# Sums of weight and token blocks on VectorE, and the third weight pair split later

## The edit

The four weight sums of each pair and the four token sums of each block are computed by VectorE, at other places of the program, and no longer by POOL. The splits of the third pair's weights (pieces 12 to 17), which began in the last pass of the first stage, all stand in the first block of the second stage, one after each of the row pairs 0 to 5 on VectorE. On ScalarE the copy `m_high` stands behind the third snapshot, and was behind the first. In the very last row pair the two output tiles between the products are put one place later.

```diff
-HI_AT = {3: (0,), ..., 13: (11,), 14: (12,), 15: (13,)}
+HI_AT = {3: (0,), ..., 13: (11,)}
 LO_AT = {i + 1: k for i, k in HI_AT.items()}
-TOKEN_SUM_AT = {2: 0, 3: 1, 4: 2, 5: 3}
-WEIGHT_SUM_AT = {**{1 + k: (0, k) for k in range(4)}, **{8 + k: (1, k) for k in range(4)}, **{13 + k: (2, k) for k in range(3)}}
-HI_LATE, LO_LATE = {1: 14, 2: 15, 3: 16, 4: 17}, {0: 13, 1: 14, 2: 15, 3: 16, 4: 17}
+WEIGHT_SUM_AT = {**{2 + k: (0, k) for k in range(4)}, **{8 + k: (1, k) for k in range(4)}}
+TOKEN_SUM_AT = {1: (0, 1), 2: (2,), 3: (3,)}
+X_LOW_AT = {6: (0,), 7: (1, 2), 12: (3,)}
+HI_LATE = {0: (12, 13), 1: (14,), 2: (15,), 3: (16,), 4: (17,)}
+LO_LATE = {0: (12,), 1: (13,), 2: (14,), 3: (15,), 4: (16,), 5: (17,)}
+SUM_LATE = {1: (0, 1), 3: (2, 3)}
...
 # POOL: weight_sum, token_sum and their calls are taken out
             with pool.Fori(0, STEPS - 1) as t:
-                for k in range(4):
-                    token_sum(t + 1, k)
                 pool.wait_ge(S["o_act"], 2 * t + 2)
...
 # ScalarE, second stage
-                            snapshot(t, s, fp, r, 0)
+                            for k in range(3):
+                                snapshot(t, s, fp, r, k)
                             if r == 0:
                                 m_high(m - 1, 1)
                             if r == 2:
                                 m_high(m, 0)
-                            for k in range(1, 4):
-                                snapshot(t, s, fp, r, k)
+                            snapshot(t, s, fp, r, 3)
...
 # VectorE: the same sums, with nc.vector.tensor_tensor
+            def token_sum(t, k):
+                if k == 0:
+                    dve.wait_ge(S["x2_loaded"], 16 * t + 16)
...
+                if k == 0:
+                    last = nc.vector.tensor_tensor(t1, b12, b11, ALU.subtract)
...
 # VectorE, last pass of the first stage, at the end of tile i
+                    for k in LO_AT.get(i, ()):
+                        low_piece(k)
+                    for k in TOKEN_SUM_AT.get(i, ()):
+                        token_sum(0, k)
+                    if i in WEIGHT_SUM_AT:
+                        weight_sum(*WEIGHT_SUM_AT[i])
+                    for part in X_LOW_AT.get(i, ()):
+                        split_low(0, 0, part)
...
 # VectorE, second stage, at the end of a row pair
+                        if first:
+                            for k in LO_LATE.get(3 * fp + r, ()):
+                                low_piece(k)
+                            for k in SUM_LATE.get(3 * fp + r, ()):
+                                weight_sum(2, k)
                         if not (isinstance(t, int) and t == STEPS - 1):
+                            if fp == 0:
+                                for k in ((0, 1), (2,), (3,))[r]:
+                                    token_sum(t + 1, k)
...
 # TensorE, in row_pair
+                final = isinstance(t, int) and t == STEPS - 1 and fp == FPAIRS - 1 and r == 2
...
-                fill(0)
+                if not final:
+                    fill(0)
...
-                fill(1)
+                fill(0 if final else 1)
...
-                fill(2)
+                fill(1 if final else 2)
```

More of the change, by code:

```diff
@@ L30 @@
 A11, A12, A22, K1, K2, S1, S2, OUT, _, S3, S4 = range(11)
-HI_AT = {3: (0,), 4: (1,), 5: (2,), 6: (3,), 7: (4,), 8: (5, 6), 9: (7,), 10: (8,), 11: (9,), 12: (10,), 13: (11,),
-         14: (12,), 15: (13,)}
+HI_AT = {3: (0,), 4: (1,), 5: (2,), 6: (3,), 7: (4,), 8: (5, 6), 9: (7,), 10: (8,), 11: (9,), 12: (10,), 13: (11,)}
 LO_AT = {i + 1: k for i, k in HI_AT.items()}
-TOKEN_SUM_AT = {2: 0, 3: 1, 4: 2, 5: 3}
-WEIGHT_SUM_AT = {**{1 + k: (0, k) for k in range(4)}, **{8 + k: (1, k) for k in range(4)}, **{13 + k: (2, k) for k in range(3)}}
-HI_LATE, LO_LATE = {1: 14, 2: 15, 3: 16, 4: 17}, {0: 13, 1: 14, 2: 15, 3: 16, 4: 17}
+WEIGHT_SUM_AT = {**{2 + k: (0, k) for k in range(4)}, **{8 + k: (1, k) for k in range(4)}}
[4 more added lines that the diff above has]
+SUM_LATE = {1: (0, 1), 3: (2, 3)}
 FILL = ((0, 0), (0, 1), (0, 2)), ((0, 3), (1, 0), (1, 1)), ((1, 2), (1, 3))
@@ L417, in g_low @@
                                         ALU.subtract).then_inc(S["glo_done"], 1)
[L419 to L463, removed]
             pool.wait_ge(S["qka_in0"], 32)
@@ L502, in step @@
                         mul_decay(*group)
[L503 to L507, removed]
             over_steps(step)
-            weight_sum(2, 3)
             with pool.Fori(0, STEPS - 1) as t:
-                for k in range(4):
-                    token_sum(t + 1, k)
                 pool.wait_ge(S["o_act"], 2 * t + 2)
@@ L784, in tokens @@
                                 m_high(m, 0)
-                            for k in range(1, 4):
-                                snapshot(t, s, fp, r, k)
+                            snapshot(t, s, fp, r, 3)
                         if r == 2 and fp == 0 and not first:
                             store_out(t - 1)
-                        if first and 3 * fp + r in HI_LATE:
-                            high_piece(HI_LATE[3 * fp + r])
+                        if first:
+                            for k in HI_LATE.get(3 * fp + r, ()):
+                                high_piece(k)
                         if fp == 1 and not (isinstance(t, int) and t == STEPS - 1):
@@ L1015, in _, with weight_sum @@
             mask_scores(1, 0)
+            def weight_sum(n, k):
+                if k == 0:
+                    dve.wait_ge(S["stage2_in0"], 16 * (n + 1))
+                    dve.wait_ge(S["stage2_in1"], 16 * (n + 1))
+                    if n == 0:
+                        low_ready(dve, TILES1 - 1)
+                if n:
+                    dve.wait_ge(S["blo_done"], PIECES * (n - 1) + (4 if k < 2 else 6))
+                a11, a21 = stage2[0][:, 0:GROUP], stage2[0][:, GROUP:]
+                a12, a22 = stage2[1][:, 0:GROUP], stage2[1][:, GROUP:]
+                s1, s2, s3, s4 = (sums[:, k * GROUP:(k + 1) * GROUP] for k in range(4))
+                if k == 0:
+                    last = nc.vector.tensor_tensor(s1, a21, a22, ALU.add)
+                if k == 1:
+                    dve.wait_ge(S["sum_done"], 4 * n + 1)
+                    last = nc.vector.tensor_tensor(s2, s1, a11, ALU.subtract)
+                if k == 2:
+                    last = nc.vector.tensor_tensor(s3, a11, a21, ALU.subtract)
+                if k == 3:
+                    dve.wait_ge(S["sum_done"], 4 * n + 2)
+                    last = nc.vector.tensor_tensor(s4, a12, s2, ALU.subtract)
+                last.then_inc(S["sum_done"], 1)
+            def token_sum(t, k):
+                if k == 0:
+                    dve.wait_ge(S["x2_loaded"], 16 * t + 16)
+                    if isinstance(t, int) and t == 0:
+                        dve.wait_ge(S["s_done"], UNITS * STEPS)
+                    wait(dve, "b_xlo", t)
+                b11, b12 = x2_in[:, 0, 0:HTOK], x2_in[:, 0, HTOK:TOK]
+                b21, b22 = x2_in[:, 1, 0:HTOK], x2_in[:, 1, HTOK:TOK]
+                t1, t2, t3, t4 = (x_sum[:, k] for k in range(4))
+                if k == 0:
+                    last = nc.vector.tensor_tensor(t1, b12, b11, ALU.subtract)
+                if k == 1:
+                    last = nc.vector.tensor_tensor(t3, b22, b12, ALU.subtract)
+                if k == 2:
+                    dve.wait_ge(S["x_sum"], 4 * t + 1)
+                    last = nc.vector.tensor_tensor(t2, b22, t1, ALU.subtract)
+                if k == 3:
+                    dve.wait_ge(S["x_sum"], 4 * t + 3)
+                    last = nc.vector.tensor_tensor(t4, b21, t2, ALU.subtract)
+                last.then_inc(S["x_sum"], 1)
             def split_low(t, s, part):
@@ L1075, in step @@
                         g_low(t - 1, half)
[L1076 to L1079, removed]
                     if attend:
+                        if ahead:
+                            scan(*nxt)
                         whole_turns(t, half)
@@ L1083, in step @@
                             fraction(t, half)
[L1084 to L1088, removed]
+                        if ahead and i:
+                            inverse(*nxt, (s + 1 + g // PAIRS) % 2)
+                        continue
+                    for k in LO_AT.get(i, ()):
[6 more added lines that the diff above has]
+                        split_low(0, 0, part)
                 if not half:
@@ L1143, in tokens @@
                             nc.vector.tensor_tensor(row_a, row_a, row_b, ALU.max).then_inc(S["m_max"], 1)
-                        if first and 3 * fp + r in LO_LATE:
-                            low_piece(LO_LATE[3 * fp + r])
+                        if first:
+                            for k in LO_LATE.get(3 * fp + r, ()):
+                                low_piece(k)
+                            for k in SUM_LATE.get(3 * fp + r, ()):
+                                weight_sum(2, k)
                         if not (isinstance(t, int) and t == STEPS - 1):
+                            if fp == 0:
```

(2 more changed lines are left out.)

## The program it belongs to

```
# q, k, v, alpha: (4, 8, 768, 48)
for t in range(S):
    state = alpha[:, :, t, :, None] * state + einsum('bhd,bhe->bhde', k[:, :, t], v[:, :, t])
    y[:, :, t] = einsum('bhd,bhde->bhe', q[:, :, t], state)
x = y.transpose(0, 2, 1, 3).reshape(3072, 384)
h = x @ w_in                              # 384 x 2048
x = (h * cos(h)) @ w_out                  # 2048 x 384
h = maximum(maximum(x @ w1, x @ w2), x @ w3)   # each 384 x 768
out = h @ w_out2                          # 768 x 384
```

## Baseline

| | |
|---|---|
| median of three runs | 899.19 us |
| profiled execution | 899.22 us |
| its span | 897.6 us |
| PE busy | 844.8 us (94%) |
| DVE busy | 621.0 us (69%) |
| ACT busy | 423.0 us (47%) |
| POOL busy | 257.1 us (29%) |

### One profiled run, no edit

One profiled execution on the slowest core, in us unless ns is written; L12 is line 12 of the kernel. 1 busy time (PEld: TensorE's weight loads), 2 busy tenths in 40 slices (PEclk: granted clock), 3 DMA queues, 4 the chain that ended last, 5 costly groups with the idle time before them and its releaser, 6 DMA issues.

```text
span 897.6 us, 15316 instructions
## 1 busy us (share of the span) xinstructions
PE 844.8 (94%) x5254; PEld 753.2 (84%) x5254; DVE 621.0 (69%) x1253; ACT 423.0 (47%) x911; POOL 257.1 (29%) x278
## 2 busy tenths in 40 slices
PE   3688899999999999999999999989999999999997
PEld 2588798888888888888888877779999999998997
DVE  8699798787778777777775457757456465556454
ACT  3575556544444444444444456545343434334342
POOL 6564353333323332333233255530010101001000
PEclk9799999999999999999999999999999999999999
DMA  9433113201320132013203002210101000100001
GB/s 246 124 109 60 42 47 71 77 19 39 71 66 18 38 74 65 13 41 74 66 15 119 1 36 69 73 71 1 37 36 36 37 36 35 35 0 35 1 36 36
DMA packets 13778, 47.24 MB, mean 53 GB/s; under 512 B 1968, under 2 KB 2480, under 8 KB 13712
## 3 DMA queue, kind: packets, MB, share of 16 engines
q1 hardware_dynamic: 12992, 42.47, 16.9%
q0 software_dynamic: 720, 3.93, 1.1%
HBM read 36.96 MB, written 9.44 MB: 52 GB/s over the span
## 4 chain that ended last, share of the span: by engine, by line
PE 39%; DVE 6%; issue 3%; ACT 2%; POOL 0%; DVEq 0%; ACTq 0%
PE h_ps L1294 4%; PE score L1294 3%; PE h_ps L1296 3%; PE h_ps L1295 3%; PE score L1296 3%; PE score L1295 3%; PE h_ps L1208 2%; PE h_ps L1210 2%; PE h_ps L1209 2%; DVE work L1143 2%; PE acc_pair L1208 1%; PE acc_pair L1210 1%; PE acc_pair L1209 1%; DVE work L1133 1%; DVE work L1139 1%
## 5 line engine op out<-in xcount | busy, mean ns | idle before, releaser
L409 POOL TENSOR_TENSOR work<-work 128x512 f32<-128x512 f32 x75 | 96.2, 1282 | 251.8 <-DVE work L977 251.8
L1208 PE MATMUL h_ps<-x_hi,w_hi 128*128 128x512 f32 (+1 forms) x336 | 130.9, 389 | 5.0 <-DVE work L963 2.5
L609 ACT ACTIVATE work<-work 128x512 f32<-128x512 f32 (+1 forms) x112 | 63.6, 568 | 139.1 <-POOL work L409 114.5
L1210 PE MATMUL h_ps<-x_lo,w_hi 128*128 128x512 f32 (+1 forms) x336 | 122.6, 365 | 0.0
L1209 PE MATMUL h_ps<-x_hi,w_lo 128*128 128x512 f32 (+1 forms) x336 | 122.3, 364 | 0.0
L963 DVE TENSOR_TENSOR work<-work,h_ps 128x512 f32<-128x512 f32 (+1 forms) x112 | 68.0, 608 | 76.9 <-ACT work L609 76.4
L1208 PE MATMUL acc_pair<-g_hi,w_hi 128*128 128x512 f32 (+1 forms) x224 | 83.7, 374 | 12.5 <-POOL g_lo L416 10.9
L593 ACT ACTIVATE work<-h_ps 128x512 f32<-128x512 f32 (+1 forms) x112 | 59.6, 532 | 68.8 <-PE h_ps L1210 68.4
L844 DVE RECIPROCAL inv_decay<-decay 112x128 f32<-112x128 f32 x96 | 90.2, 942 | 0.1
L616 ACT ACTIVATE g_hi<-work 128x512 fp32r<-128x512 f32 (+1 forms) x112 | 63.4, 566 | 43.7 <-DVE work L963 41.5
L1209 PE MATMUL acc_pair<-g_hi,w_lo 128*128 128x512 f32 (+1 forms) x224 | 81.4, 363 | 0.0
(11 more groups left out here) (191 smaller groups left out, 2373.0 us busy)
## 6 DMA issues: line engine op xcount, KB each, us to landing
raw<-qka SPq DMA_DIRECT2D x46, 288.0 KB, 4.7
v_pad<-val SPq DMA_DIRECT2D x24, 288.0 KB, 3.1
block_out<-x SPq DMA_DIRECT2D x6, 768.0 KB, 3.4
x_in<-block_out SPq DMA_DIRECT2D x6, 768.0 KB, 4.3
raw<-wb SPq DMA_DIRECT2D x12, 384.0 KB, 3.0
out<-raw POOLq DMA_DIRECT2D x5, 768.0 KB, 3.6
stage_own<-wa SPq DMA_DIRECT2D x6, 384.0 KB, 4.6
x<-wa SPq DMA_DIRECT2D x6, 384.0 KB, 4.4
```

Source lines behind the costliest of these rows:

```text
L409: nc.gpsimd.tensor_tensor(frac[:], turns[:], whole[:], ALU.subtract).then_inc(S["frac_done"], 1)
L609: nc.scalar.activation(cosine[:, cols], frac[:, cols], ACT.Sin, scale=-TURN if half else TURN).then_inc(S["cos_done"], 1)
L1208: mm(ps, w_hi[:, w_at], xh, start=first, stop=False)
L1210: return mm(ps, w_hi[:, w_at], xl, start=False, stop=final)
```

## Measured

The kernel now needs 0.68% less time.

The changed kernel takes 892.71 us (median of 8 runs, 888.57 to 895.37) against 897.86 us (896.31 to 901.64, 8 runs) for the kernel before: a ratio of 0.9932, 95% interval 0.9906 to 0.9957 (estimated from the single runs; the quotient of the two medians is 0.9943).

What follows compares the result with a forecast made beforehand. Where the change acts, TensorE was taken to set the pace. The terms summed as 899.2 - 6.9 - 0.5 - 1.5 + 2.6 = 892.9 us; predicted 892.8 us, 8 times in 10 between 889.5 and 896.3.

Steps and rivals of the forecast that it cites:

- The long waits, 6.9 us, are saved: Second stage, blocks 1 to 4: TensorE's waits for ScalarE's copies of partial sums go, saving nearly 3.7 + 3.2 = 6.9 us.
- A late maximum delays nothing that TensorE needs soon: ScalarE, second stage: with m_high behind the third copy, a late VectorE maximum no longer makes TensorE wait; part of the 6.9 us.
- VectorE has room for the sums: Second stage: 24 token sums of about 0.35 us and 12 weight sums of about 0.5 us lie in VectorE's idle time.
- One new wait at row pair 6, 2.6 us, for piece 17: Token 0: VectorE splits piece 17 only after row pair 5's last maximum; 2.4 us of work, 2.6 us with semaphores.
- The held-back output tile: Before the last products: it fills part of the 1.8 us wait, giving 0.4 to 0.6 us.
- The last pass of the first stage: Less POOL work beside VectorE and fewer pieces there should save about 1.5 us of small waits.
- The rival: Last pass: in-order VectorE meets loads and sums, delays gating 0.7 us on 16 tiles, 11 us: 903 us; slower given 0.03.

## Looking back

### Why the prediction was right in the total and wrong in its parts

**The total.** Forecast 892.8 us, measured 892.71 us; so close a match is luck. The gain of the later blocks was put too low, and so was the loss in the first block, and these two errors mostly cancelled. The forecast also started from 899.2 us, the median of three runs of the kernel before; that of eight is 897.86 us. It forecast a gain of 6.4 us, and the medians show 5.15 us.

**The main cause of the measured outcome.** Two things that VectorE's maximum held back were removed, and each pays by itself. ScalarE's m_high, once for each hidden tile, waits for that maximum and, standing ahead of the second copy of partial sums, made TensorE wait too. Once a block, in blocks 1 to 4, POOL's token sums stretched the maximum from 0.70 to about 2.2 us on top. Two kernels with only one of the two edits hold them apart. A period of the second stage (one block, from VectorE's copy of its finished output to the next; mean of the last three) took:

| | m_high behind the first copy | m_high behind the third copy |
|---|---|---|
| sums on POOL | 50.2 us (kernel before) | 49.1 us |
| sums on VectorE | 48.7 us | 47.8 us (changed kernel) |

Moving the sums alone gives 1.5 us a period, moving m_high alone 1.1 us, both 2.4 us. ScalarE's m_high stood for the maximum 38.3 us in all in the second stage before, 33.0 us with the sums alone moved, 8.6 us with m_high alone moved, and 5.7 us with both.

The rest of the balance is read between marks that both traces have. From the output copy of block 0 to the end the second stage is 11.3 + 1.7 = 13.0 us shorter. The first block gives 7.2 us back, and the last pass of the first stage gains 1.9 us: 13.0 - 7.2 + 1.9 = 7.7 us. Of these, 1.7 us are a lower granted clock before (next paragraph), which leaves 6.0 us. The medians show 5.15 us, and the ratio's interval, a gain of 0.43 to 0.94%, is 3.9 to 8.4 us.

**"The long waits, 6.9 us, are saved": right in mechanism, mis-sized.** It added the waits that the list of TensorE's waits shows for blocks 1 to 4. The stretch from the output copy of block 0 to that of block 4 became 11.3 us shorter. Part of that is the clock: in the trace of before the granted clock was 0.97 from 650 to 660 us and 0.86 from 660 to 670 us, about 10 x 0.03 + 10 x 0.14 = 1.7 us, and in that of the changed kernel it was 1.00. The clock fell right after a wait of 1.8 us that the change removes; whether it fell because of it is open (last section). The last three periods, all at full clock, gained 7.2 us. What the list left out are the short delays behind m_high where the maximum was not stretched: with m_high at its old place and the sums on VectorE, no wait over 0.2 us is listed between the first block and the last products, yet each period is 0.9 us longer and a 40 us window holds 303 matmuls, not 311.

**"A late maximum delays nothing that TensorE needs soon": true only of an unstretched one.** With m_high moved alone and the sums left on POOL, the maximum still took 1.95 us in the block looked at, m_high waited for it, and the fourth copy behind m_high came late: waits of up to 1.4 us remained. In the changed kernel, whose maximum is unstretched, 740 to 780 us is full.

**"VectorE has room for the sums": right in the later blocks.** From 660 to 860 us TensorE misses 0.02 us of 200. The sums took a little more than forecast: 0.42 us each for the tokens (0.35 forecast) and 0.55 us for the weights (0.5). It was wrong as a statement about the first block, because it counted work and not waits. VectorE works in order, and the first token sum of block 1 held it 4.83 us until the load of that block had landed at 599.2 us; row pair 1's addition stood behind it. With these sums one row pair later, TensorE's waits of 1.9 and 0.4 us vanish; that kernel's first block was no shorter (63.8 against 63.5 us), in an execution with a lower clock there, so their 2.3 us stand on the list of waits alone. A wait of 1.4 us stays, with two copies of weight pieces (1.27 us) on ScalarE ahead of the first snapshot of row pair 1. The kernel before has no such copies there, and its wait at that place is 0.2 us. No run moved only those copies, so that this is the cause is likely and not shown.

**"One new wait at row pair 6, 2.6 us, for piece 17": right in place, too low.** This row pair, the first of the third pair of hidden tiles, needs the last piece of its weights, which VectorE splits just before. The wait was 3.4 us. The forecast added up what VectorE does from the addition of the second bank (L1138) on, and that part took the 2.4 us that it gave it. But TensorE had stopped a microsecond before that addition: the path begins with the addition of the first bank (L1132), which starts 1.3 us earlier and has row pair 5's other maximum (L1135) between itself and the second addition, shown as issue. The changed kernel's own chain of waits has it (start us, us, what):

```profile
620.49 0.70 DVE work L1132
621.25 0.57 issue
621.82 0.69 DVE work L1138
622.54 0.69 DVE work L1142
623.23 0.47 DVE w_lo L1025
623.70 0.48 DVE w_more L1025
624.22 0.38 PE score L1300
```

With piece 17 split after row pair 4 instead of 5, the wait is gone, the first block is 3.7 us shorter and the kernel takes 887.75 us, 0.9885 of the kernel before. So the place of one piece cost more than half of what the first block lost.

**The small terms.** The held-back output tile was put at 0.5 us. It shortened the wait before the last products from 1.8 to 1.2 us. The whole end is 1.7 us shorter, of which the place of m_high gives most (42.2 to 40.9 us with that edit alone); with both edits it is 40.5 us. The last pass of the first stage, put at 1.5 us, gained 1.9 us. No run separates POOL's absence from the later splits there, so which of them gives it stays open.

**The rival**, VectorE holding back the gating in the last pass for a total of 903 us, did not come: that pass became shorter.

### What to carry to other kernels

Look for an operation that waits long and stands, in an engine's program, ahead of short ones that the bound engine needs: moving m_high behind two more copies, with nothing else changed, took the kernel from 897.4 to 889.1 us (0.9903, 0.9882 to 0.9925); from the end of the pass before the last to the end of the trace it gained 7.5 us, and the whole change 7.7 us. When work moves to another engine that works in order, check the first pass by itself: room for it in the busy time says nothing about a load that has not landed or a piece that the next step waits for. Of the 7.2 us lost here the piece cost 3.7, by the distance of two marks, and the load about 2.3, by the list of waits. For the size of a gain on an engine that is always nearly busy, compare the number of its instructions in equal windows and the distance of a repeated mark, not only its listed waits; and judge a total that came out right by its parts.

### What the runs showed of the hardware

With m_high moved and the sums left on POOL, VectorE's maximum L1143, which has both inputs in SBUF, took 1.95 us from 748.50 us beside POOL's sums; without them it takes 0.69 us. Its neighbour L1139, which reads one input from PSUM, took 0.68 us from 747.70 us, beside POOL's first sum. This agrees with the Trainium skill, "SBUF — State Buffer", section "Who interferes with whom": a VectorE instruction with two SBUF inputs contends with a GpSimd one that reads SBUF, and one with a single SBUF input does not. Here the hold-up spanned several POOL instructions, not one: L1143 started at 748.50 us, POOL ran its second and third sum until 749.89 us, L1143 ended at 750.45 us, and POOL's fourth sum was then the one stretched, to 1.06 us.

The moved sums are also cheaper where they went: 0.42 us for 256 elements on VectorE where POOL took 0.72 to 0.75 us, or 1.06 us beside the maximum.

In the second stage a wait of TensorE was in some executions followed by a lower granted clock, and so cost more than its own length. In the trace of before, a wait of 1.8 us ended at 659.1 us; the matmuls behind it started 0.21 us apart until 662.6 us and 0.12 us apart from then on, and the clock in 660 to 662 us was 0.50, the lower of its two levels (1.2 GHz). With block 1's token sums a row pair later the wait of 3.4 us ended at 624.2 us, and the clock in 626 to 628 us was 0.50. With m_high at its old place it was 0.50 in 628 to 632 us, behind the same wait. In the changed kernel's own profiled execution that wait was followed by a clock of 1.00. What decides between the two is not shown. Over whole executions the mean clock was 0.983 to 0.992 in the 22 of the three kernels that have this wait, and 0.989 to 0.994 in the 22 of the three that do not; the clock of the first 100 us is in these means as well. So part of what separates the 5.15 us of the medians from the 7.7 us between the marks may be this clock; no run isolates it.

Between executions the code that the change does not touch moved as a whole: its mark before the last pass lies at 428.2 to 430.2 us in four of the six profiled executions and at 424.6 and 424.8 us in two (those with m_high alone moved and with piece 17 earlier). The whole of this spread arises before the first such mark, at 154.1 to 159.6 us: from there to the mark before the last pass all six took 270.5 or 270.6 us, at a clock of 1.00, while the mean clock from 20 to 100 us was 0.94 in the two early ones and 0.89 to 0.91 in the other four. Not all of the distance of a single span from another is an effect of an edit; the differences between marks agree to some tenths: the pass from there to the end of the first stage took 164.6 to 164.7 us in all four kernels that have the changed version of it.
